# Ten low parts of weights on GpSimd, another order of the first loads, and a changed layer border and last block in a three-layer kernel

**Profiler page.** The page is one execution under the profiler, slowest core; times in us unless marked ns, Lnnn a source line. Parts: engine busy times, 40 slices in busy tenths (PEclk is TensorE's granted clock), DMA queues, the critical chain, the costliest instruction groups (busy, mean ns, idle before and its releaser), DMA issues. The chain is left out here.

```text
span 1757.0 us, 30249 instructions
## 1 busy us (share of the span) xinstructions
PE 1733.8 (99%) x10402; PEld 1571.2 (89%) x10402; DVE 1248.8 (71%) x2206; ACT 937.9 (53%) x1749; POOL 531.9 (30%) x530
## 2 busy tenths in 40 slices
PE   8899999999999999999999999999999999999998
PEld 7899999999999999999998878888888888888887
DVE  7866676657766677576646878777777777777775
ACT  4533333333333333333346677777767676767675
POOL 3333332323323332333332323232323232222222
PEclk9999999999999999999999999999999999999999
DMA  9423332324323233232244010100000000101000
GB/s 240 121 75 72 81 83 67 84 60 94 77 66 88 66 88 73 63 89 59 55 134 133 1 48 1 48 1 35 15 25 24 15 33 1 48 0 48 0 25 24
DMA packets 269605, 103.75 MB, mean 59 GB/s; under 512 B 221344, under 2 KB 245920, under 8 KB 269472
## 3 DMA queue, kind: packets, MB, share of 16 engines
q1 hardware_dynamic: 267120, 101.50, 22.1%
q10 hardware_dynamic: 2352, 0.59, 0.2%
HBM read 69.90 MB, written 32.15 MB: 58 GB/s over the span
## 5 line engine op out<-in xcount | busy, mean ns | idle before, releaser
L1230 POOL TENSOR_TENSOR ga_lo<-g_a,ga_hi 128x288 fp32r<-128x288 f32 x256 | 216.4, 845 | 606.5 <-ACT ga_hi L743 606.5
L1239 POOL TENSOR_TENSOR gb_lo<-g_b,gb_hi 128x512 fp32r<-128x512 f32 x144 | 189.5, 1316 | 537.4 <-ACT gb_hi L786 537.4
L542 PE MATMUL hid<-xa_hi,w_hi 128*128 128x288 f32 x960 | 287.9, 300 | 0.4 <-DVE g_a L1035 0.4
L737 ACT ACTIVATE e_a<-e_a 128x288 f32<-128x288 f32 x256 | 113.5, 444 | 322.5 <-DVE e_a L1027 322.0
L542 PE MATMUL hid<-xa_hi,w_lo 128*128 128x288 f32 x960 | 283.1, 295 | 0.0
L542 PE MATMUL hid<-xa_lo,w_hi 128*128 128x288 f32 x960 | 282.7, 294 | 0.0
L570 PE MATMUL acc<-ga_hi,w_hi 128*128 128x288 f32 x1024 | 280.1, 295 | 0.0
L571 PE MATMUL acc<-ga_hi,w_lo 128*128 128x288 f32 x1024 | 279.9, 295 | 0.0
L607 PE MATMUL acc<-w_hi,gb_hi 128*128 128x512 f32 x576 | 229.5, 398 | 4.1 <-ACT x_sb L751 2.5
L592 PE MATMUL hid<-xb_hi,w_lo 128*128 128x512 f32 x576 | 227.4, 395 | 0.0
L592 PE MATMUL hid<-xb_lo,w_hi 128*128 128x512 f32 x576 | 227.2, 394 | 0.0
(11 more groups left out here) (134 smaller groups left out, 3408.0 us busy)
## 6 DMA issues: line engine op xcount, KB each, us to landing
p_t<-prob_t SPq DMA_DIRECT2D x135, 96.0 KB, 2.1
pt_lo<-p_t SPq DMA_DIRECT2D x45, 288.0 KB, 2.8
x_t<-x_sb SPq DMA_DIRECT2D x64, 144.0 KB, 1.8
xb_lo<-x_t SPq DMA_DIRECT2D x9, 1024.0 KB, 5.0
out<-out_sb SPq DMA_DIRECT2D x36, 256.0 KB, 2.0
q_raw<-in_q SPq DMA_DIRECT2D x240, 36.0 KB, 1.9
kv_raw<-in_k SPq DMA_DIRECT2D x32, 256.0 KB, 4.8
kv_raw<-in_v SPq DMA_DIRECT2D x64, 128.0 KB, 6.5
```

The source lines that it names most:

```text
L542: last = mm(hid[f % 2][:, 0:UN], w[:, f, c * P:(c + 1) * P], x[half][:, c, :], start=(n == 0), stop=(n == 3 * KT - 1))
L737: nc.scalar.activation(e_a[:, f % 2, :], e_a[:, f % 2, :], ACT.Exp).then_inc(exp_done, 1)
L1230: nc.gpsimd.tensor_tensor(ga_lo[:, f % 2, :], g_a[:, f % 2, :], ga_hi[:, f % 2, :].bitcast(F32), ALU.subtract).then_inc(ga_lo_done, 1)
L1239: nc.gpsimd.tensor_tensor(gb_lo[f // 2 % 2][:, f % 2, :], g_b[:, f % 2, :], gb_hi[f // 2 % 2][:, f % 2, :].bitcast(F32), ALU.subtract).the ...
```

**Old kernel.**

- median of 3 runs: 1756.93 us (1754.88 to 1757.4)
- profiled execution: time, span: 1758.73 us, 1757.0 us
- TensorE matmuls busy: 1733.8 us (99%)
- VectorE busy: 1248.8 us (71%)
- ScalarE busy: 937.9 us (53%)
- GpSimd busy: 531.9 us (30%)
- mean granted TensorE clock: 0.996

**Computes.**

```python
# q, k, v: (8, 8, 576, 64); keys and values are averaged over groups of 8 tokens
k_p = k.reshape(B, H, Sp, pool, D).mean(axis=3)
v_p = v.reshape(B, H, Sp, pool, D).mean(axis=3)
attn = softmax(q @ k_p.T / sqrt(D))            # 576 x 72 per head
x = (attn @ v_p) -> (4608, 512)
h = x @ w1_in                                  # (4608, 2048)
x2 = where(h > 0, h, exp(min(h, 0)) - 1) @ w1_out
h = x2 @ w2_in
P = a[0] + a[1] * h + a[2] * h**2 + a[3] * h**3
Q = 1 + abs(b[0]) * abs(h) + abs(b[1]) * h**2
out = (P / (Q + 1e-6)) @ w2_out
```

**Change tried.** Ten of the 32 low parts go to GpSimd: chunks 5, 7, 10, 13, 14 in the first unit and the last five of layer two in its first tile. In the first unit the remaining low parts stand behind the probabilities' work from step 8 on, and the next batch's key and value pieces are loaded and summed some steps earlier. In the prologue the queries of batch 0 go into SyncE's queue behind the keys, and the values' last two pieces into ScalarE's; the first weight split stands behind the first probabilities. At the layer border the last eviction of layer one stands ahead of the logarithm and exponential of layer two's step 1. The last step of the last tile is done in two halves of 256 tokens, with the four output blocks evicted in turn by ScalarE (0, 2) and VectorE (1, 3) as each is finished, and stored from two queues.

```diff
-KV_POOL0 = [(0, 8), (0, 9), (0, 10), (0, 12), (0, 13), (1, 0), (1, 1), ...
-KV_LOAD0 = [(0, 4), (0, 5), (0, 9), (0, 10), (0, 11), (0, 13), (0, 14), ...
+KV_POOL0 = [(0, 6), (0, 7), (0, 9), (0, 10), (0, 12), (1, 0), (1, 1), ...
+KV_LOAD0 = [(0, 3), (0, 4), (0, 7), (0, 8), (0, 10), (0, 11), (0, 13), ...
+W_POOL = [5, 7, 10, 13, 14] + list(range(2 * NF - WREST, 2 * NF))
+W_VEC = [c for c in range(2 * NF) if c not in W_POOL]
# sync, start
-            for j in range(NPIECE):
-                load_piece(0, j, kv_raw0[:, j, :], kv0_in[j])
+            for j in range(NC + KT):
+                if j == NC:
+                    for r in range(NAT):
+                        sp.dma_start(q_raw0[0:AT, r, :].rearrange("t (h d) -> t h d", d=D),
+                                     q[0, :, r * AT:(r + 1) * AT, :].rearrange("h t d -> t h d")
+                                     ).then_inc(q0_in[r], 16)
+                load_piece(sp, 0, j, kv_raw0[:, j, :], kv0_in[j])
# scalar, start
-            for r in range(NAT):
-                act.dma_start(q_raw0[0:AT, r, :].rearrange("t (h d) -> t h d", d=D), ...
+            act.wait_ge(kv0_in[2], 16)
+            for j in range(NC + KT, NPIECE):
+                load_piece(act, 0, j, kv_raw0[:, j, :], kv0_in[j])
             keys_out(-1)
...
+            values_hi(-1)
+            prob_hi(-1, 1, 0)
             split_w_hi(0)
-            prob_hi(-1, 1, 0)
-            values_hi(-1)
# vector, start
+            values_lo(-1)
+            prob_lo(-1, 1, 0)
             split_w_lo(0)
-            prob_lo(-1, 1, 0)
-            values_lo(-1)
# tensor, start
             pool_values0(0, KT, P, 0)
+            pool_values0(KT, NPT, AT, KT * D)
             prob_transpose0(0)
-            pool_values0(KT, NPT, AT, KT * D)
# vector, first unit
-                    if first and f + PRE_W <= NF:
+                    if first and f < 8:
                         split_w_lo(f + PRE_W - 1)
...
+                    if first and 8 <= f <= NF - PRE_W:
+                        split_w_lo(f + PRE_W - 1)
# gpsimd, first unit (after ga_split_lo) and first tile (after gb_split_lo)
+            def split_w_lo(c):
+                if c not in W_POOL:
+                    return
+                pool.wait_ge(w_hi_done, c + 1)
+                nc.gpsimd.tensor_tensor(w_lo[:, c % NF, :], w_raw[:, c % NF, :],
+                                        w_hi[:, c % NF, :].bitcast(F32), ALU.subtract
+                                        ).then_inc(w_lo_pool, 1)
+                    if known and 2 * b + half == 0 and f + PRE_W < NF:
+                        split_w_lo(f + PRE_W)
+                    if known and j == 0 and f < WREST:
+                        split_w_lo(2 * NF - WREST + f)
# scalar, last unit (layer border)
                         if f == NF - 1:
                             gb_split_hi(0, 0)
+                            x2_evict(PAIRS, 0)
                         seed_ln(f + ELAG - NF, f + ELAG - NF)
                         seed_exp(f + ELAG - NF, f + ELAG - NF)
-                        if f == NF - 1:
-                            x2_evict(PAIRS, 0)
# tensor, last tile: up_b of step 15 in two halves; then
+            def down_b_last():
+                f = NF - 1
+                for h in range(2):
+                    pe.wait_ge(gb_hi_done, LAST + h + 1)
+                    for i in (2 * h, 2 * h + 1):
+                        g = gb_hi[f // 2 % 2][:, f % 2, i * P:(i + 1) * P]
+                        mm(acc[i][:], g, w_hi[:, f, DM:], start=False, stop=False)
+                        mm(acc[i][:], g, w_lo[:, f, DM:], start=False, stop=False)
+                    pe.wait_ge(gb_lo_done, LAST + h + 1)
+                    for i in (2 * h, 2 * h + 1):
+                        mm(acc[i][:], gb_lo[f // 2 % 2][:, f % 2, i * P:(i + 1) * P], w_hi[:, f, DM:],
+                           start=False, stop=True).then_inc(acc_last, 1)
# scalar, end (vector does the same for blocks 1 and 3, which SyncE stores)
-            out_evict(NTB - 1)
+            for n, i in enumerate((0, 2)):
+                act.wait_ge(acc_last, i + 1)
+                act.wait_ge(out_out[i], 16 * (NTB - 1))
+                nc.scalar.mul(out_sb[:, i, :], acc[i][:], -1.0).then_inc(out_done, 1)
+                act.wait_ge(out_done, 4 * (NTB - 1) + n + 1)
+                act.dma_start(out_rows[4 * (NTB - 1) + i], out_sb[:, i, :]).then_inc(out_out[i], 16)
```

More of the change, by code:

```diff
@@ L64 @@
 KV_LOAD = [(0, 0), (0, 0), (0, 4), (0, 7), (0, 7), (0, 10), (0, 10), (0, 13), (0, 14), (1, 0), (1, 4)]
-KV_POOL0 = [(0, 8), (0, 9), (0, 10), (0, 12), (0, 13), (1, 0), (1, 1), (1, 3), (1, 4), (1, 6), (1, 7)]
-KV_LOAD0 = [(0, 4), (0, 5), (0, 9), (0, 10), (0, 11), (0, 13), (0, 14), (1, 1), (1, 2), (1, 4), (1, 5)]
+KV_POOL0 = [(0, 6), (0, 7), (0, 9), (0, 10), (0, 12), (1, 0), (1, 1), (1, 3), (1, 4), (1, 6), (1, 7)]
+KV_LOAD0 = [(0, 3), (0, 4), (0, 7), (0, 8), (0, 10), (0, 11), (0, 13), (1, 1), (1, 2), (1, 4), (1, 5)]
 SC_STEPS = [-1, 2, 5]
@@ L218, in build @@
     w_lo_done = sem("w_lo_done")
+    w_lo_pool = sem("w_lo_pool")
     kv_summed = sem("kv_summed")
@@ L269, in build @@
     acc_b = sem("acc_b")
+    acc_last = sem("acc_last")
+    out_last = sem("out_last")
     out_done = sem("out_done")
@@ L286, in step_no, with part, hid_b, load_piece @@
         return b * 32 + (16 * half + f)
+    NS = NTB * NF
+    LAST = NS - 1
+    def part(t):
+        if isinstance(t, int) and t >= LAST:
+            return slice((t - LAST) * (TB // 2), (t - LAST + 1) * (TB // 2))
+        return slice(0, TB)
+    def hid_b(t, f):
+        return hid[(f + (3 if isinstance(t, int) and t > LAST else 2)) % 4]
+    def load_piece(eng, bn, j, dst, landed):
+        one = slice(bn, bn + 1) if isinstance(bn, int) else bass.ds(bn, 1)
+        if j < NC:
+            rows = P if j < NC - 1 else LASTROWS
+            src = kv_rows[0][one, j * P:j * P + rows, :]
+            eng.dma_start(dst[0:rows, :], src.rearrange("b r n -> (b r) n")).then_inc(landed, 16)
+        elif j < NC + KT:
+            for e in range(2):
+                src = v_heads[one, 2 * (j - NC) + e, 0:SMAIN, :].rearrange("b s n -> (b s) n")
+                eng.dma_start(dst[e * SMAIN:(e + 1) * SMAIN, :], src).then_inc(landed, 16)
+        else:
+            g = j - NC - KT
+            src = v_heads[one, 4 * g:4 * g + 4, SMAIN:SP, :].rearrange("b h s n -> (b h) s n")
+            for c in range(3):
+                eng.dma_start(dst[c * TR:(c + 1) * TR, :], src).then_inc(landed, 16)
     block = nc.Block()
@@ L306, in load_kv @@
                     sp.wait_ge(kv_summed, b * NPIECE + (NPIECE + max(j - 1, 0)))
[L307 to L323, removed]
+                load_piece(sp, b + 1, j, kv_raw[:, j % 2, :], kv_in[j % 2])
             def turn_probs(b, half, i):
@@ L447, in _ @@
             tile(NTB - 1, 0)
-            for i in range(4):
-                store_out(NTB - 1, i)
+            for n, i in enumerate((1, 3)):
+                sp.wait_ge(out_last, n + 1)
+                sp.dma_start(out_rows[4 * (NTB - 1) + i], out_sb[:, i, :]).then_inc(out_out[i], 16)
             for i in range(4):
@@ L545, in up_a, with weights_low @@
                 last.then_inc(ha_psum, 1)
+            def weights_low(c):
+                if c in W_POOL:
+                    pe.wait_ge(w_lo_pool, W_POOL.index(c) + 1)
+                else:
+                    pe.wait_ge(w_lo_done, W_VEC.index(c) + 1)
             def up_a_first(f):
@@ L555, in up_a_first @@
                            start=(c == 0 and x is xa_hi), stop=False)
-                pe.wait_ge(w_lo_done, f + 1)
+                weights_low(f)
                 for c in range(KT):
@@ L581, in up_b @@
                 if first:
-                    pe.wait_ge(w_lo_done, NF + f + 1)
+                    weights_low(NF + f)
                     if f in (2, 3):
@@ L613, in down_b, with up_b_last @@
                 last.then_inc(acc_b, 1)
+            def up_b_last(par):
+                f = NF - 1
+                for t in (LAST, LAST + 1):
+                    pe.wait_ge(m_done, t - 3)
+                    cs = part(t)
+                    n = 0
+                    for c in range(KT):
+                        for w, x in ((w_hi, xb_hi), (w_lo, xb_hi), (w_hi, xb_lo)):
+                            last = mm(hid_b(t, f)[:, cs], w[:, f, c * P:(c + 1) * P], x[par][:, c, cs],
+                                      start=(n == 0), stop=(n == 3 * KT - 1))
+                            n += 1
+                    last.then_inc(hb_psum, 1)
+            def down_b_last():
+                f = NF - 1
+                for h in range(2):
[8 more added lines that the diff above has]
+                           start=False, stop=True).then_inc(acc_last, 1)
             def unit(b, half):
@@ L675, in tile @@
                 for f in range(NF):
-                    if f + LAGB < NF:
+                    if last and f + LAGB == NF - 1:
+                        up_b_last(par)
```

(81 more changed lines are left out.)

**Predicted.** TensorE, busy 1733.8 of 1757.0 us, was the bound, leaving only idle time and low-clock stretches to win. Terms 1 + 3.7 + 1 + 2.5 + 0.5 + 1.2 = 9.9, less about 1, gave 9 us: 1748 us, range 1743.5 to 1754.

**Effect.** Change in run time: +0.32%.

The changed kernel takes 1763.11 us (median of 6 runs, 1759.43 to 1764.69) against 1757.16 us for the kernel before on the same chip: 1.0032 times as long, 95% interval 1.0019 to 1.0045. It is slower, by about 6 us.

The account below looks back on a forecast made before the run.

Parts of the forecast that it names:

- A gain of 3 us at the border: Border of the layers: 2.5 us of TensorE's wait for layer one's eviction goes, and 0.5 us of low clock returns.
- The strongest way to the other side: GpSimd's low parts (about 2.6 us) hold VectorE, ten costing some 1.2 us each; first unit's wait stays, about 1762 us; slower 0.05.
- New waits: Waits the change itself would add, no place named: about 1 us taken off the summed gain of 9.9 us.
- A gain of 1 us at the start: Start: of the 2.84 us the keys' first transposes wait, about 1 us back with queries queued behind the keys.
- A gain of 4.7 us in the first unit: First unit: the probabilities' last low part comes 3.7 us earlier, removing nearly the whole 4.04 us wait; 1 us from clock.
- A gain of 1.2 us at the end: End: one eviction of about 0.6 us instead of four taking 2.06 us gains 1.4, less 0.2 for split matmuls.

**Why the prediction was wrong.**

The main cause of the loss is the five low parts of layer two's last weights that GpSimd makes in the first tile. They hold VectorE, which makes the activation g that TensorE waits for. With these back on VectorE and nothing else changed, the kernel took 0.9991 of the time of the kernel before instead of 1.0032; added alone to the kernel before, they cost 9.2 us (1765.68 against 1756.44 us). Against a forecast gain of 9 us, the border of the layers came out about 12 us worse and the start about 4 to 6 us worse.

- **A gain of 3 us at the border (2.5 us of wait and half a microsecond of clock): wrong step, and wrong in sign.** The wait of 2.5 us for the last eviction of layer one did go. But freeing TensorE's first step only moved the wait: with VectorE making the five low parts, as before, and the early eviction kept, the stage from the end of layer one to the end of tile 0 took 93.2 us against 93.39 before, and 3.1 us of waits for the high part of g stood in place of the 2.5 us. With GpSimd making them it took 102.3 us. The wait in a row says what ends last at that instruction, not what the stage gains when it goes.
- **The strongest way to the other side, some 1.2 us for each low part on GpSimd: the right mechanism, at the wrong place.** The forecast named it for all ten, with the first unit's wait as what it would spoil, and its sum put nothing for it beyond 1 us of new waits. Its time of about 1762 us lies near the measured one by luck, since the first unit gained and the five at the border alone cost 9 us. GpSimd's subtraction takes 2.4 us there, and VectorE's product of g, 0.69 us in most steps, took 2.5 us beside it; the next instruction with two SBUF inputs took 1.75 to 1.78 us instead of 0.75, beside GpSimd's next subtraction. That is 1.8 + 1.0 us in a step, less the 1.2 us that VectorE no longer spends on the low part itself: 1.6 us, and a step did go from 6.1 us (the first three of the five) to 7.8 us. With GpSimd writing zeros for the same length of time instead of subtracting, so that it read nothing, the product took 0.69 us and the border 95.9 us. The Trainium skill states this rule: in "SBUF — State Buffer", section "Who interferes with whom", a VectorE instruction with two SBUF inputs contends with a GpSimd instruction that reads SBUF, not with one that only writes. The same page of the Trainium skill, section "SBUF: two separate sides", says that whichever of the two starts first holds the shared access for its whole length. The trace agrees: 2.5 us beside a subtraction that had started 0.43 us earlier, 0.69 us beside fills. Moving a subtraction from VectorE to GpSimd thus freed VectorE of 1.2 us and held it for 1.8 us in each of these steps.
- **New waits, counted as 1 us: mis-sized.** They came to 8.7 us at the border. 5.2 us of that went with the reading, as the fills show. The remaining 3.5 us is GpSimd's own order: the weight's low part waits for ScalarE's rounding, and the next low part of g, which TensorE needs, stands behind it.
- **A gain of 1 us at the start: wrong in sign.** The keys were turned earlier, as argued, by 2.7 us in the profiled execution and by 1.1 and 1.3 us in two other kernels with the same start. But TensorE's next need was the values, and these came too late: a wait of 5.9 us, a granted clock of 0.5 (1.2 of 2.4 GHz) from 18 to 22 us, and the first product of unit 0 at 32.64 us instead of 29.38 (33.88 and 34.25 us in the two others). The forecast followed the queries and keys and left out the values behind them. With the old loads and the new order of the work that product stood at 29.38 us, and with the whole start put back the time fell by 2.8 us (border on GpSimd) and by about 5 us (border on VectorE: 0.9991 to 0.9961).
- **A gain of 4.7 us in the first unit: the right mechanism, somewhat too large.** It became 3.4 us (74.43 to 71.03 us), and between 1.6 and 3.4 us in the six profiled executions with this part. The wait of 4.04 us fell to 0.47 us, by 3.6 us where 3.7 were forecast; the clock of the stretch went from 0.95 to 1.00 (to between 0.95 and 1.00 in the six), while waits for g and for one weight's low part came to 4.2 us (1.5 before), which the sum had left out. VectorE was held up here too (an update of 96 x 8 sums took 2.36 us instead of 0.17), and the unit became shorter all the same; VectorE also lost five low parts of 1.2 us, but no run separates these from the new order of VectorE's work and the earlier key and value pieces.
- **A gain of 1.2 us at the end: right.** The last tile and its stores took 1.5 to 1.8 us less.

So the parts that gain are real. With the border's low parts on VectorE and the old start, the rest of the change took 1751.97 us against 1758.27 us, 0.9961 (0.9948 to 0.9973). Left open: why units 1 to 15 took 1.4 us less in every kernel with the change (the difference stands in five of the even-numbered units, 56.6 us each where the kernel before took 56.7 to 57.1 us), and why two of the profiled executions, that of the changed kernel and that of the kernel before with the border's low parts on GpSimd, ran each of tiles 2 to 7 in 89.07 us where all others took 89.49 us.

**What to carry to other kernels.**

Before work goes to an engine that looks idle, look at what it reads and at what runs beside it: a subtraction on GpSimd that reads SBUF held VectorE for longer (1.8 us) than the subtraction would have taken on VectorE (1.2 us). The price of such a hold can stand in the trace already: here the update of 96 x 8 sums took 0.17 us alone and 0.8 us beside GpSimd in the kernel before. Then look at the order of the idle engine's queue: work that waits for a third engine delays whatever stands behind it, here a part that TensorE needed in every step. And when a transfer is moved ahead, follow those that fall behind it to the first instruction that needs them.

**What the runs showed of the hardware.**

- Which of VectorE's instructions were stretched beside GpSimd's subtraction: those with both inputs in SBUF (the product of g from 0.69 to 2.5 us, the update of q from 0.75 to 1.78 us, the low part of the probabilities from 0.55 to 2.06 us) and a tensor_scalar on 96 x 8 elements with one SBUF input (0.17 to 2.36 us). Those in the first unit that read one input from PSUM kept their time beside it (0.44 us for the subtraction of the row maxima, 0.45 us for the minimum with zero).
- It goes the other way too: where VectorE's subtraction of 128 x 1024 (1.21 us) started together with GpSimd's, at 78.98 us in the changed kernel, GpSimd's took 3.47 us instead of 2.4.
- GpSimd's fill of 128 x 1024 took 0.95 us where its subtraction of that size took 2.4 us and VectorE's 1.22 us.
- Reordered loads of nearly the same bytes gave the keys 1.1 to 2.7 us earlier and the values later: TensorE's sums of them began between 17.9 and 18.1 us without a wait in the kernels with the old loads, and at 19.73, 19.88 and 20.92 us, after 4.4 to 5.9 us of wait, in three with the new ones.
